# Token tiles per batch, block loads of x and a convolution by channel in a fused convolution and two-layer expert kernel

## The edit

A tile is now 256 neighbouring tokens of each of the two batches. The last six tokens of a tile stay in the on-chip buffers as the halo of the next, so no halo is loaded. For tile 0, x arrives in one DMA per batch; VectorE convolves the 128 main channels with unnormalised taps, and TensorE convolves the 64 rest channels by products with seven diagonal matrices; the normalisation is put into the rounding. From tile 1 on x is loaded from DRAM in blocks (12 DMAs a tile), turned by VectorE, and convolved with channels on the partitions: tile 1 by ScalarE (main products) and GpSimd (the rest), later tiles by GpSimd alone. The transposes and the moves of tile 1 and later are gone. The weight loads are issued without a wait for x. The order of weight splits on ScalarE and GpSimd changes with this. The core of the diff:

```diff
             def load(tile):
-                sp.wait_ge(conv_step, conv_done(tile - 1) - 1)
-                sp.dma_start(x_in[:, 0:RAW_SLABS, :],
-                             xf[:, bass.ds(tile * SLABS_PER_TILE - HALO, RAW_SLABS), :]).then_inc(x_loaded, 16)
+                if not isinstance(tile, int) or tile > 1:
+                    sp.wait_ge(x_turn_done, (tile - 1) * X_TURNS)
+                for b in range(BATCH):
+                    rows = turned_rows(x, b)[:, bass.ds(tile * TILE_BLOCKS, TILE_BLOCKS), :]
+                    for g in range(DM // TURN):
+                        dst = x_blocks[g * TURN:(g + 1) * TURN, b * SPAN:(b + 1) * SPAN]
+                        sp.dma_start(dst.rearrange("t (u c) -> t u c", c=TURN), rows[:, :, g * TURN:(g + 1) * TURN]
+                                     ).then_inc(main_x_moved, 16)
...
             load_first()
-            sp.wait_ge(x_loaded, 16)
-            sp.wait_ge(x_halo, 16 * BATCH)
             for part in range(W_PIECES):
                 load_piece(0, part)
                 load_piece(1, part)
-            load_raw(2)
-            load_second()
-            for n in range(3, 12):
+            for n in range(2, 4):
+                load_raw(n)
+            load(1)
+            for n in range(4, 10):
                 load_raw(n)
             load(2)
...
+            def convolve(tile, between=None):                     # GpSimd
+                base = conv_done(tile - 1)
+                pool.wait_ge(x_from_dve, tile * 2)
+                pool.wait_ge(x_turn_done, tile * X_TURNS)
+                for k in range(TAPS):
...
+                    into = x_sum[:, :, :] if k == 0 else by_batch(main_prod[k % 2])
+                    tap = own_tap(own_n, OWN_MAIN, k).unsqueeze(2).to_broadcast([P, BATCH, SPAN])
+                    nc.gpsimd.tensor_tensor(into, main_window(k), tap, ALU.mult).then_inc(conv_step, 1)
...
+                    multiply_rest(k).then_inc(conv_step, 1)
+                    if k > 0:
...
+                        nc.gpsimd.tensor_tensor(x_sum_flat, x_sum_flat, main_prod[k % 2], ALU.add).then_inc(conv_step, 1)
...
+                        add_rest(k).then_inc(conv_step, 1)
...
+            split_weights(2)
             split_rest(1)
-            split_weights(2)
...
             split_in(3)
             split_weights(3)
...
+            convolve_second([4, 5, 6, 7])
+            split_weights(8)
+            split_weights(9)
+            sum_y(0)
+            convolve(2, between={2: [10], 4: [11]})
+            for n in range(12, 16):
                 split_weights(n)
...
             def prepare(tile):
                 if sums_on_pool(tile - 1):
                     sum_y(tile - 1)
-                convolve(tile + 2, result=tile - 2)
+                convolve(tile + 1)
+                sum_out(tile - 2)
...
+            def convolve_rest():                                  # TensorE
+                pe.wait_ge(rest_raw_ready, 1)
+                for k in range(TAPS):
+                    pe.wait_ge(diag_ready, k + 1)
+                    for b in range(BATCH):
+                        rows = slice(b * DR, (b + 1) * DR)
+                        ins = nc.tensor.matmul(acc1[b][:, k:SPAN], diags[k][rows, :],
+                                               x_raw_rest[rows, HALO:HALO + SPAN - k],
+                                               start=k == 0, stop=k == TAPS - 1)
...
-            for k in range(CONV_OPS_0 - 3, CONV_OPS_0):
-                pe.wait_ge(conv_sum, k)
-                warm_up(h[1])
-            pe.wait_ge(conv_sum, CONV_OPS_0)
-            warm_up(h[1], HALF_TT)
+            convolve_rest()
             run_head(slot)
...
-                if n == FIRST_PREP_STEP:
-                    down1_by_hi(back(tile, side, s, SOLO_LAG))
-                    transpose_x(1, acc1)
...
+                if FIRST_UPS - 1 <= n < BEHIND - 1:
                     up1(back(tile, side, s, -1))
...
+            PRODUCT_SLOTS = {5: [0, 1], 7: [2, 3], 9: [4], 10: [5], 11: [6]}      # ScalarE, tile 1
...
-        EARLY = dict(turn={5: [0], 6: [1]}, hi={5: [0], 6: [1]}, lo={7: [0], 8: [1]})
+        PREP_FIRST = dict(turn={2: [0], 3: [1], 4: [2]}, hi={13: [0, 1]}, lo={14: [0, 1]})
+        PREP_SECOND = dict(turn={2: [0], 3: [1], 4: [2]}, hi={13: [0], 14: [1]}, lo={14: [0], 15: [1]})
+        PREP = dict(turn={2: [0, 1], 3: [2]}, hi={10: [0], 11: [1]}, lo={12: [0], 13: [1]})
...
             dve.wait_ge(xt_main_ready, 1)
+            nc.vector.tensor_scalar(x_sum[:, :, :], xt_by_batch, own_tap(own_e, OWN_MAIN, 0), None, ALU.mult
+                                    ).then_inc(conv_sum, 1)
...
+            for k in range(1, TAPS):
...
+                dve.wait_ge(conv_sum, k)
+                nc.vector.scalar_tensor_tensor(x_sum[:, :, k:SPAN], xt_by_batch[:, :, 0:SPAN - k],
+                                               own_tap(own_e, OWN_MAIN, k), x_sum[:, :, k:SPAN], ALU.mult, ALU.add
+                                               ).then_inc(conv_sum, 1)
```

More of the change, by code:

```diff
@@ L55, in conv_mlp_mlp, with turned_rows @@
     OUT_CHUNK = F_TILES // 4
[L56 to L62, removed]
+    SPAN = TT // BATCH
+    TILE_BLOCKS = SPAN // TURN
+    assert DR * 2 == P and TT == 512 and D == HEADS * HEAD_D and BATCH * DR == P
+    def turned_rows(t, b):
+        return t[b].rearrange("(u t) d -> t u d", t=TURN)
+    out_by_batch = out.rearrange("(b s) d -> b s d", b=BATCH)
     with ExitStack() as ctx:
@@ L76, in conv_mlp_mlp @@
         raw = [sb(f"raw{k}", [P, IN_CHUNK]) for k in range(RAW_RING)]
[L78 to L83, removed]
+        x_first = sb("x_first", [P, SLABS_PER_TILE, D])
+        last_low = sb("last_low", [P, SLABS_PER_TILE, D])
+        x_blocks = sb("x_blocks", [P, TT])
+        rest_blocks = sb("rest_blocks", [P, SPAN])
+        x_raw = sb("x_raw", [P, BATCH, HALO + SPAN])
+        x_raw_rest = sb("x_raw_rest", [P, HALO + SPAN])
+        x_sum = sb("x_sum", [P, BATCH, SPAN])
+        x_sum_rest = sb("x_sum_rest", [P, TT])
+        sel = sb("sel", [P, P])
+        more_diags = sb("more_diags", [P, 3 * P])
+        rest_prod1 = sb("rest_prod1", [P, SPAN])
+        spare = sb("spare", [P, 110])
         x_set = [[sb(f"x_{k}_{side}", [P, TT], FP32R) for k in ("hi", "lo", "rest")] for side in "ab"]
@@ L218, in conv_mlp_mlp, with own_tap, main_convolved, rest_convolved @@
         slab_stored = sem("slab_stored")
[L220 to L243, removed]
-        def conv_done(tile):
-            return (2 * tile - 1) * CONV_STEPS
-        BLOCK = 32
-        MOVES = D // BLOCK
+        def own_tap(taps_of, which, k):
+            return taps_of[:, which, TAPS - 1 - k:TAPS - k]
+        FIRST_MAIN_ADDS = [3, 6, 10, 12, 15, 18]
+        FIRST_REST_ADDS = [4, 7, 9, 13, 16, 19]
+        FIRST_CONV_STEPS = 3 * TAPS - 2
+        CONV_STEPS = 4 * TAPS - 2
+        second_prod = [x_sum_flat] + [t[:, :] for t in gate1] + main_prod + [t[:, 0:TT] for t in stage]
+        def conv_done(tile):
+            if isinstance(tile, int) and tile == 0:
+                return 0
+            return FIRST_CONV_STEPS + (tile - 1) * CONV_STEPS
+        def main_convolved(tile):
+            return FIRST_MAIN_ADDS[-1] if isinstance(tile, int) and tile == 1 else conv_done(tile) - 1
+        def rest_convolved(tile):
+            return conv_done(tile)
+        X_TURNS = BATCH + 1
         def back(tile, side, s, by):
@@ L256, in back @@
                 tile, side, s = tile - 1, 1 - side, s + F_TILES
+            while s >= F_TILES:
+                tile, side, s = tile + 1, 1 - side, s - F_TILES
             if isinstance(tile, int) and not 0 <= tile < TILES:
@@ L355, in prepares @@
         def prepares(tile):
-            return not isinstance(tile, int) or 2 <= tile + 1 < TILES
+            return not isinstance(tile, int) or tile + 1 < TILES
         def shift_y(tile):
@@ L493, in load_first @@
             def load_first():
-                sp.dma_start(x_in[:, HALO:RAW_SLABS, :], xf[:, 0:SLABS_PER_TILE, :]).then_inc(x_loaded, 16)
                 for b in range(BATCH):
[L496 to L500, removed]
+                    sp.dma_start(x_first[:, 2 * b:2 * b + 2, :], x[b, 0:SPAN, :].rearrange("(q p) d -> p q d", p=P)
+                                 ).then_inc(first_x_loaded[b], 16)
             def load(tile):
-                sp.wait_ge(conv_step, conv_done(tile - 1) - 1)
-                if isinstance(tile, int) and tile == 2:
-                    sp.wait_ge(conv_act, ACT_TAPS_0 + TAPS)
-                sp.dma_start(x_in[:, 0:RAW_SLABS, :],
-                             xf[:, bass.ds(tile * SLABS_PER_TILE - HALO, RAW_SLABS), :]).then_inc(x_loaded, 16)
+                if not isinstance(tile, int) or tile > 1:
[7 more added lines that the diff above has]
+                for b in range(BATCH):
+                    rows = turned_rows(x, b)[:, bass.ds(tile * TILE_BLOCKS, TILE_BLOCKS), :]
+                    for g in range(DR // TURN):
+                        p = b * DR + g * TURN
```

(166 more changed lines are left out.)

371 lines of the change are left out of this document (132 added, 239 removed), and 6 rows, old and new, of the table SPLIT_SLOTS.

## What the kernel has to compute

```python
w = np.exp(weight - np.max(weight, axis=-1, keepdims=True))
w = w / (np.sum(w, axis=-1, keepdims=True) + 1e-09)
x_pad = np.concatenate([np.zeros((B, K - 1, D)), x], axis=1)
out = np.einsum('hk,bskhg->bshg', w, x_unf)      # x_unf: windows of K tokens of x_pad
x = out.reshape(B * S, D)                        # 8192 x 192
h = x @ w_in1
g = np.where(h >= 1, h, np.where(h <= -1, 0.0, (h + 1) ** 2 / 4))
x = g @ w_out1
h = x @ w_in2
g = h * (1.0 / (1.0 + np.exp(-1.702 * h)))
return g @ w_out2
```

## Where the time went without the edit

| | us |
|---|---|
| median of 3 runs | 1131.77 (1131.53 to 1131.77) |
| span of the profiled execution, from first to last instruction | 1130.4 |
| TensorE matmul busy | 1123.4 (99%) |
| VectorE busy | 826.5 (73%) |
| ScalarE busy | 704.2 (62%) |
| GpSimd busy | 467.6 (41%) |

### Its profile

The page is one execution under the profiler, slowest core; times in us unless marked ns, Lnnn a source line. Parts: engine busy times, 40 slices in busy tenths (PEclk is TensorE's granted clock), DMA queues, the critical chain, the costliest instruction groups (busy, mean ns, idle before and its releaser), DMA issues.

```text
span 1130.4 us, 26162 instructions
## 1 busy us (share of the span) xinstructions
PE 1123.4 (99%) x9626; PEld 1076.1 (95%) x9626; DVE 826.5 (73%) x1185; ACT 704.2 (62%) x1229; POOL 467.6 (41%) x459
## 2 busy tenths in 40 slices
PE   8999999999999999999999999999999999999998
PEld 5879999999999999999999999999999999999998
DVE  7987787777777777776777777777777777766643
ACT  5886666666666655666656656566665656666564
POOL 7998663361714518054180632707236171000000
PEclk9999999999999999999999999999999999999999
DMA  6312112020010200202010020200202000000001
GB/s 180 101 45 71 43 23 50 2 56 9 16 50 6 55 6 15 50 10 55 2 50 16 12 53 1 54 11 15 50 3 55 8 16 16 8 9 1 15 4 27
DMA packets 108952, 35.87 MB, mean 32 GB/s; under 512 B 101042, under 2 KB 105394, under 8 KB 108848
## 3 DMA queue, kind: packets, MB, share of 16 engines
q1 hardware_dynamic: 108848, 34.34, 12.9%
HBM read 22.50 MB, written 6.29 MB: 25 GB/s over the span
## 4 chain that ended last, share of the span: by engine, by line
PE 97%; DVE 1%; ACT 1%; issue 0%; POOL 0%; DVEq 0%; POOLq 0%
PE h_all L916 4%; PE acc_all L987 4%; PE h_all L925 4%; PE h_all L923 4%; PE acc_all L960 4%; PE acc_all L962 4%; PE acc_all L990 4%; PE h_all L921 4%; PE acc_all L995 4%; PE acc_all L974 4%; PE h_all L919 4%; PE acc_all L992 4%; PE acc_all L972 4%; PE acc_all L966 4%; PE h_all L893 4%; PE h_all L903 4%
## 5 line engine op out<-in xcount | busy, mean ns | idle before, releaser
L1395 ACT ACTIVATE g_hi<-h_all 128x512 fp32r<-128x512 f32 x256 | 153.3, 599 | 216.6 <-PE h_all L927 196.5
L1606 DVE TENSOR_TENSOR g_lo<-gate,g_hi 128x512 fp32r<-128x512 f32 x232 | 195.4, 842 | 105.8 <-ACT g_hi L1372 99.7
L1611 DVE TENSOR_TENSOR g_lo<-h_all,g_hi 128x512 fp32r<-128x512 f32 x256 | 176.9, 691 | 116.3 <-ACT h_all L1398 114.8
L1372 ACT ACTIVATE g_hi<-gate 128x512 fp32r<-128x512 f32 x232 | 146.6, 632 | 141.3 <-DVE gate L1600 141.3
L1591 DVE TENSOR_SCALAR clip<-h_all 128x512 f32<-128x512 f32 x255 | 175.2, 687 | 39.0 <-PE h_all L925 37.0
L641 POOL TENSOR_TENSOR x_conv<-x_conv,prod 128x384 f32<-128x384 f32 (+1 forms) x173 | 191.0, 1104 | 2.4
L1353 ACT ACTIVATE clip<-clip,half 128x512 f32<-128x512 f32 x255 | 182.1, 714 | 3.9 <-DVE clip L1591 3.2
L636 POOL TENSOR_TENSOR prod<-x_in,tap_w 128x384 f32<-128x384 f32 (+1 forms) x174 | 166.0, 961 | 11.8 <-DMA x_in<-in_x 4.3
L1600 DVE TENSOR_TENSOR gate<-h_all,clip 128x512 f32<-128x512 f32 x232 | 160.5, 692 | 5.9 <-ACT clip L1353 0.7
L636 POOL TENSOR_TENSOR x_conv<-x_in,tap_w 128x384 f32<-128x384 f32 x28 | 31.3, 1116 | 298.0 <-DVE x_rest_a L1676 150.4
L1398 ACT ACTIVATE h_all<-h_all 128x512 f32<-128x512 f32 x256 | 152.5, 596 | 0.0
(11 more groups left out here) (431 smaller groups left out, 4794.4 us busy)
## 6 DMA issues: line engine op xcount, KB each, us to landing
x_in<-in_x SPq DMA_DIRECT2D x14, 960.0 KB, 4.9
out_y<-raw SPq DMA_DIRECT2D x360, 16.0 KB, 1.4
raw<-x_conv SPq DMA_DIRECT2D x336, 16.0 KB, 1.8
raw<-in_moe_w_out SPq DMA_DIRECT2D x6, 384.0 KB, 3.9
raw<-in_moe_w_in SPq DMA_DIRECT2D x8, 256.0 KB, 4.0
raw<-in_moe_w_in SPq DMA_DIRECT2D x3, 512.0 KB, 3.3
x_in<-in_x SPq DMA_DIRECT2D x2, 384.0 KB, 5.5
stage<-in_moe_w_out SPq DMA_DIRECT2D x2, 384.0 KB, 5.8
```

The costliest lines, as they stand in the source:

```text
L1372: nc.scalar.activation(g1_hi[step.s % G_RING][:, :], gate1_of(step)[:, :], ACT.Copy).then_inc(g1_hi_ready, 1)
L1395: nc.scalar.activation(gate2_hi(step)[:, :], src, ACT.Gelu_apprx_sigmoid).then_inc(g2_hi_ready, 1)
L1606: nc.vector.tensor_tensor(g1_lo[k][:, :], gate1_of(step)[:, :], g1_hi[k][:, :].bitcast(FP32), ALU.subtract).then_inc(g1_lo_ready, 1)
L1611: nc.vector.tensor_tensor(gate2_lo(step)[:, :], bank2(step)[:, :], gate2_hi(step)[:, :].bitcast(FP32), ALU.subtract).then_inc(g2_lo_ready, 1)
```

## Forecast, written ahead of the run

TensorE was taken to bound the kernel, busy 1123.4 of 1130.4 us. An earlier start (1.2 to 2.5 us), tile 1's transposes (0.95) and nothing later save 2.1 to 3.5, likeliest 2.9: 1128.9 us, range 1126.5 to 1132.5.

## Measured

The kernel now needs 3.2% more time.

The changed kernel takes 1168.04 us (1167.71 to 1168.96) against 1131.65 us (1131.51 to 1131.77) for the kernel before: a ratio of 1.0322 [1.031, 1.0334], 36.4 us slower. The spans of the two profiled executions are 1167.2 and 1130.4 us, 36.8 us apart.

What follows compares the result with a forecast made beforehand.

Steps and rivals of the forecast that it cites:

- The change leaves its up and down products as they are: TensorE's up and down products throughout: unchanged, so only the start, tile 1's preparation and a new lateness can move the end.
- terms for tile 1: Preparation of tile 1: its eight transposes, 0.95 us in the chain, disappear.
- later tiles: GpSimd's work per tile after tile 1: about 26 us, fits between turn and rounding, so nothing expected there.
- The start: Before step 0 ends: rest channels go to TensorE, rounding begins sooner, TensorE's unbroken run starts 1.2 to 2.5 us earlier.
- way to slower: Tile 1: GpSimd finishes convolving only near 45 us, ScalarE waits since 42, TensorE runs dry, 1134 us; slower 0.17.

## Looking back

### Why the prediction was wrong

The prediction said 1128.9 us with 1126.5 to 1132.5, faster with a chance of 0.57; the kernel took 1168.04 us.

**The main cause.** Each 512-column product follows the one before it in its half of the array after 233.3 ns and not after 226.8. Over about 4556 products in each half of the part that holds both layers this is some 29.6 of the 36.8 us between the two spans. The change replaces the tiles listed ahead of those that TensorE streams, and by the author's estimate it so puts every streamed tile 32 bytes further from the weights; no trace shows the addresses. Two runs show what 32 bytes do: an unused tile of 32 bytes put into the kernel before, at that place, made it 1161.40 us (from 1131.60) with products 233.3 ns apart; 32 bytes taken out of the changed kernel made it 1144.72 us (from 1168.04) with products 227.0 ns apart. The kernel before with weights and streamed tiles both moved by 64 bytes took 1131.75 us, as without, and with the streamed tiles alone moved by 64 bytes 1150.36 us. So the offset between the two matters, and not a streamed tile's address alone; why it costs time, and whether the weight load has a part in it, stays open.

**The step that failed** is "The change leaves its up and down products as they are". The instructions are the same; their distance is not (233.3 for 226.8 ns), and 32 bytes taken out ahead of their operands brought it back to 227.0. With TensorE busy for 1123 of 1130 us, 3% on each product goes into the end nearly in full. Nothing in the profile before could show this cost, but the list of tiles in the diff could have made one ask where its operands come to lie. It is not the only step that failed: with the 32 bytes taken out the kernel still took 1144.72 us, above the range, so the terms for tile 1 (0.95 us saved) and for later tiles (nothing) were wrong as well.

**The start: the mechanism was right, the gain did not last.** The convolution of the rest channels on TensorE was to take 3.3 us if its two row groups overlap, and it took 3.3 (8.65 to 11.91 us). Step 0 was to end earlier, so that TensorE's unbroken run starts 1.2 to 2.5 us earlier, and the first clip, VectorE's first operation on the result of step 0, came 2.4 us earlier (16.63 for 19.01 us). But the clock granted from 14 to 21 us was 0.76 (0.50 from 15 to 17 us) where it had been 1.00; by the first down product 0.8 us was left. TensorE had been idle for 2.3 us ahead of the first product. That alone does not explain the lower clock: in the run with the 32 bytes taken out the same wait of 2.3 us stood there (step 0 began at 13.24 us, for 14.18), the clock stayed at 1.00, and the first down product came at 17.87 us. What brought the lower clock stays open.

**Tile 1: the transposes went, and waits came.** The prediction took 0.95 us off for the transposes and put its way to slower on a late GpSimd near 45 us. GpSimd was late with tile 1, even later than that: it ended at 49.45 us, and the chain of work that ended last runs mostly through it from 27 to 49 us. So that way to slower did open, though ScalarE's rounding waited only 0.24 us for GpSimd. TensorE itself was held up at two places: it waited 1.8 us at 33 us for the split of the weights of the rest channels, which stands in GpSimd's list behind tile 1's x, for whose turn GpSimd had waited 4.4 us, and 2.0 us at 55 us for a residue (the low part that rounding leaves) that VectorE needed 2.77 us for beside a GpSimd split of 2.36 us. The part with both layers began 4.6 us later than before (75.45 for 70.84 us). With the 32 bytes taken out it began no earlier (75.49 us), though its first down product came 2.6 us sooner than in the kernel as changed: these waits grew to 2.8 and 2.3 us, and 1.0 to 1.5 us after each the granted clock fell to 0.5 for 3.4 us. These readings come from the traces alone; no run took the waits away.

**Later tiles: the sum was right, the place was not.** GpSimd's convolution takes 25.9 us a tile, as forecast (about 26), and TensorE never waits for its result. "I expect nothing there" overlooked that it now runs while VectorE makes the residue `y_rest` of layer 2's input: 1.54 us instead of 0.69 (with the 32 bytes out; 1.42 in the kernel as changed), and the next `g_lo`, the residue of the rounded gate that a down product streams, comes late. At the slower distance of products most of this is hidden (0.6 us of wait in all). At the faster one, the gaps between 512-column products in the part that holds both layers add 22.7 us to their normal pace, where the kernel before has 15.9, most of it at the end, where other products stand in the gaps. That is 6.8 of the 7.5 us by which this part was still longer. Moving GpSimd's work three steps on brought `y_rest` back to 0.69 us, and then `g_lo` met two GpSimd operations and took 2.29 us; the kernel took 1150.56 us, no gain.

### What to carry to other kernels

When a change adds, removes or resizes on-chip tiles, compare where TensorE's operands lie before and after, and where otherwise equal products have moved further apart, put in or take out a pad before anything else is reasoned about (here 32 bytes took the kernel before from 1131.60 to 1161.40 us). Measure a product's pace by the distance of starts, or by counts in a fixed stretch, since "busy" shows 99% at either pace. When a bounding engine becomes faster, count the waits that its own slowness was hiding: here 32.5 us were expected back and 23.3 came.

### What the runs showed of the hardware that was not expected

- The pace of a 512-column product depends on where the streamed tile lies against the weights: 226.8 ns at the layout of before, 233.3 at 32 bytes further, mostly 229 to 233 (changing within one execution) at 64, 226.8 with both moved by 64. Other offsets, 128 bytes for one, were not tried, and why it costs up to 6.5 ns a product stays open.
- With only the down products' operands moved the up products slowed too, to 230.5 ns, and the kernel took 1155.23 us: 23.6 of the 29.8 us that the shift of all streamed tiles cost.
- VectorE's `g_lo`, 0.84 us on average in the kernel before, took 2.29 us beside two GpSimd operations in a row (1.29 and 1.03 us), where `y_rest`, 0.69 us before, took 1.53 us beside one of 1.29.
